# Three large SBUF regions of a fused attention, expert and MLP kernel start 64 bytes further on

### What is the reference?

```python
# 1. local attention: window of 16 to each side, plus one summary key and value per block of 32
k_sum = max over each block of k;  v_sum = mean over each block of v
scores = concat(mask(|i-j| < 16, scale * q @ k.T), scale * q @ k_sum.T + log(32))
x = softmax(scores) @ concat(v, v_sum)                     # then (B, S, 512)

# 2. four experts of causal attention (width 64), the best two of each token by x @ w_gate
for e in range(4):
    ye = softmax(causal(scale * (x@wq[e]) @ (x@wk[e]).T)) @ (x@wv[e]) @ wo[e]
    out += gate_weight[e] * ye

# 3. mixing of tokens at rank 32, then an MLP 512 -> 2048 -> 512
u = out + (out.T @ U @ V).T
result = u + relu(u @ w_ch1) @ w_ch2
```

### What does the change do?

A pad of 16 float32 numbers (64 bytes) per partition is allocated before the first region. `proj`, `expert` and `local`, and `x_tok` between the last two, start 64 bytes later in every partition. The tensors ahead of the pad stay where they are. Instructions, their order, their sizes and their waits are as before.

```diff
@@ -163,6 +163,7 @@
                 self.at += bytes_
                 return t
 
+        sb("pad", [P, 16], F32)
         proj = Region("proj", 48.25)
         win_hi = proj.place("win_hi", [P, KC, CIN], F32R)
         win_lo = proj.place("win_lo", [P, KC, CIN], F32R)
```

### Where does the old version spend its time?

How to read it: one execution, slowest core, us unless ns; L and a number is a source line. 1 busy time by engine, 2 the same in 40 slices (tenths; PEclk the granted TensorE clock), 3 DMA queues, 4 the chain that set the end, 5 groups by cost and what they waited for, 6 DMA issues and landing times.

```text
span 444.2 us, 8152 instructions
## 1 busy us (share of the span) xinstructions
PE 435.1 (98%) x3356; PEld 373.2 (84%) x3356; DVE 189.4 (43%) x416; ACT 163.2 (37%) x357; POOL 71.3 (16%) x78
## 2 busy tenths in 40 slices
PE   8899999999999999999999999999999999999997
PEld 6789988889899988889888888888888888888885
DVE  6676468884676476533444442210111111111110
ACT  2676147774773258752222222221111113111112
POOL 3378500000101407102333330000000000000000
PEclk9999999999999999999999999999999999999999
DMA  8975128603336153000324210001000002000002
GB/s 237 260 167 175 50 72 238 171 4 80 81 101 212 52 134 135 2 1 1 116 98 142 72 49 0 2 34 61 1 0 1 0 0 97 0 0 1 0 1 94
DMA packets 25349, 32.70 MB, mean 74 GB/s; under 512 B 14720, under 2 KB 14736, under 8 KB 25312
## 3 DMA queue, kind: packets, MB, share of 16 engines
q1 hardware_dynamic: 24656, 29.57, 23.1%
q0 software_dynamic: 656, 2.60, 1.8%
HBM read 25.87 MB, written 3.15 MB: 65 GB/s over the span
## 4 chain that ended last, share of the span: by engine, by line
PE 87%; ACT 4%; DVE 3%; DMA 2%; SPq 2%; issue 1%; DVEq 0%; ACTq 0%
PE ps L1061 21%; PE ps L1063 21%; PE ps L1062 21%; PE ps L1134 5%; PE ps L1115 4%; PE ps L1014 3%; PE ps L1043 2%; PE ps L1100 2%; PE ps L1027 2%; SPq L321 2%; PE ps L1102 2%; ACT probs L569 2%; DMA vT<-in_v_cols 1%; PE ps L1142 1%; ACT probs L529 1%; DVE neg_max L833 1%
## 5 line engine op out<-in xcount | busy, mean ns | idle before, releaser
L881 DVE SCALAR_TENSOR_TENSOR h_lo<-ps,h_hi 128x512 fp32r<-128x512 f32 x48 | 33.1, 691 | 139.4 <-ACT h_hi L608 139.1
L608 ACT ACTIVATE h_hi<-ps 128x512 fp32r<-128x512 f32 x48 | 28.8, 600 | 141.7 <-PE ps L1063 141.7
L1062 PE MATMUL ps<-h_lo,w2b_hi 128*128 128x512 f32 x156 | 61.0, 391 | 0.0
L1063 PE MATMUL ps<-h_hi,w2b_lo 128*128 128x512 f32 x156 | 60.9, 391 | 0.0
L1061 PE MATMUL ps<-h_hi,w2b_hi 128*128 128x512 f32 x156 | 60.8, 390 | 0.0
L1063 PE MATMUL ps<-y_hi,wf_lo 128*128 128x512 f32 x96 | 37.9, 395 | 0.0
L1061 PE MATMUL ps<-y_hi,wf_hi 128*128 128x512 f32 x96 | 37.8, 393 | 0.0
L1062 PE MATMUL ps<-y_lo,wf_hi 128*128 128x512 f32 x96 | 37.7, 393 | 0.0
L1061 PEld LDWEIGHTS ps<-h_hi,w2b_hi 128*128 128x128 f32 x156 | 29.3, 188 | 6.7
L1062 PEld LDWEIGHTS ps<-h_lo,w2b_hi 128*128 128x128 f32 x156 | 29.3, 188 | 6.5
L833 DVE TENSOR_REDUCE neg_max<-ps 128x1 f32<-128x768 f32 (+5 forms) x48 | 27.7, 619 | 16.4 <-ACT probs L569 8.4
(11 more groups left out here) (144 smaller groups left out, 862.7 us busy)
## 6 DMA issues: line engine op xcount, KB each, us to landing
v_win<-in_v_rows SPq DMA_DIRECT2D x24, 195.0 KB, 3.1
stage<-in_w_up SPq DMA_DIRECT2D x8, 512.0 KB, 3.9
w_stage<-in_w_down SPq DMA_DIRECT2D x16, 256.0 KB, 4.5
kT<-in_k_cols SPq DMA_DIRECT2D x8, 400.0 KB, 6.2
q_bd<-in_q_tiles SPq DMA_DIRECT2D x48, 64.0 KB, 3.9
vT<-in_v_cols SPq DMA_DIRECT2D x8, 384.0 KB, 6.4
q_b<-q_a SPq DMA_DIRECT2D x16, 192.0 KB, 3.3
out_t<-out_sb SPq DMA_DIRECT2D x11, 256.0 KB, 2.1
```

The costliest lines, as they stand in the source:

```text
L608: nc.scalar.activation(h_hi[:, n % 2, :], bank(4 + n % 2), ACT.Relu).then_inc(h_hi_made, 1)
L881: nc.vector.scalar_tensor_tensor(h_lo[:, n % 2, :], bank(4 + n % 2), 0.0, h_hi[:, n % 2, :], ALU.max, ALU.subtract).then_inc(h_ready, 1)
L1062: mm(out, w_hi, x_lo, start=False, stop=False, skip_group_check=True)
L1063: return mm(out, w_lo, x_hi, start=False, stop=stop, skip_group_check=True)
```

### How fast was the old version?

| | before |
|---|---|
| median of 3 runs | 446.42 us (445.81 to 446.92) |
| the profiled execution's own time | 445.96 us |
| its span | 444.2 us |
| PE busy | 435.1 us (98%) |
| PE weight loads busy | 373.2 us (84%) |
| VectorE, ScalarE, GpSimd busy | 189.4, 163.2, 71.3 us |
| granted TensorE clock | 1.00 over the whole span |
| bytes moved by DMA | 32.70 MB |

### What was expected?

TensorE, busy 98% of the span, was taken to bound the kernel. The likeliest sum of effects was nothing, with a few tenths of a us of scatter, giving 446.3 us, range 444.2 to 449.2 us.

### What happened to the run time?

The edit hardly moved the run time (+0.40%).

The change makes the kernel slower by about 0.4%: 448.00 us as the median of 20 runs (446.45 to 450.21) against 446.47 us of the kernel before in 20 runs (445.15 to 448.12). The ratio is 1.0040, with a 95% interval of 1.0026 to 1.0053. The medians lie 1.5 us apart and the means (448.21 and 446.47 us) 1.7 us, since the times of the changed kernel reach further up; the ratio stands for 1.8 us.

A forecast was written before the change was run, and what follows sets the result against it.

The forecast's parts named there:

- the clock has nothing to give: TensorE in the MLP: its granted clock is already 1.00, so no gain can come from the clock.
- no instruction, byte or wait is added: Whole kernel: the change can act only through the speed of single instructions whose operands lie in the moved regions.
- only TensorE's own pace can carry a loss in the MLP to the end: MLP: VectorE and ScalarE work 15% of the time and could lose tens of ns per instruction unseen.
- nothing: Whole kernel, likeliest case: no change beyond a few tenths of a us of scatter; 49% chance of staying within 0.3%.
- belong to the change from one accumulation to the next: MLP matmuls of y with wf: their extra 6 ns come from standing between two other accumulations, so they more likely stay.
- a displacement common to all three regions keeps their distances: The three moved regions: the same displacement for all keeps their distances to each other, supporting no change.
- a possible gain: MLP, y with wf: the move could remove 6 ns from 288 matmuls, 1.7 us; faster by over 0.3%: 24%.
- The strongest way to the other side: MLP: 6 ns more on 576 matmuls of h with w2a and w2b, 3.5 us, about 449.9 us; slower by over 0.3%: 27%.

### Why was the prediction wrong?

The prediction was 446.3 us, no measurable change; measured were 448.00 us against 446.47, 0.4% slower. It took it that the clock has nothing to give, that no instruction, byte or wait is added, and that only TensorE's own pace can carry a loss in the MLP to the end. That held: the clock stayed at 1.00, TensorE stayed busy without a pause in the MLP, and it did 218 matmuls in 50 us in place of 220. The tensors at issue are the MLP's input y, its folded first weights wf, its hidden activations h and its second weights w2; a period is one round of 18 matmuls, six of y with wf and twelve of h with w2.

The step that failed is the one from there to "nothing". It said that the 232 ns of the y matmuls against the 226 ns of the h matmuls belong to the change from one accumulation to the next and stay, and that a displacement common to all three regions keeps their distances. The distances between the regions were kept, but y, the MLP's input, lies outside them, and its distance to wf, w2 and h changed. The prediction saw that y stays and the weights move, and used it only for a possible gain.

**The main cause that was shown: the MLP's matmuls run slower because wf, w2 and h lie 64 bytes further from y.** The period of 18 matmuls in tiles 1 and 2 went from 4127 to 4160 ns, and the two tiles took 0.96 us more. With only these operands moved the period was 4160 ns and the kernel 0.18% slower (0.06 to 0.30%); with the regions moved but these operands put back the period was 4127 ns; with everything moved, y included, it was 4127 ns too. So the loss is one of relative, not absolute places. It is not chance either: the changed kernel's second profile gave the same lengths of both tiles to the ns. And the rows that were put down to the change of accumulation were an effect of placement: with the regions moved by 128 bytes, where y, wf, w2 and h start alike modulo 256 bytes, the period fell to 4080 ns, 226.7 ns for every matmul, and the kernel took 444.56 us against the 446.67 us of the kernel before beside it (ratio 0.9958).

The strongest way to the other side that the prediction named, 6 ns on every matmul of h with w2, had the right place but the wrong size: 3.5 us, where tiles 1 and 2 lost 0.96 us and tile 0 nothing (83.74 us against 83.72). In tile 0, where other products are mixed in, the change worked both ways: the rounds with a folding of weights between them went from 7009 to 7042 ns and those without, which alternate with them, from 4165 to 4124 ns. In tiles 1 and 2 the loss was not spread over all the matmuls of h; uneven gaps at the start of each period lasted for about sixteen matmuls instead of nine, which is 33 ns per period.

The second part of the loss was not foreseen at all. The measured loss is 1.5 us by the medians and 1.8 us by the ratio, and the MLP explains 0.96. The rest, 0.6 to 0.8 us, could come from the input phase, the time up to the start of matmul number 300 of the 3356: where the region with the destinations of keys, queries and value windows lay 64 bytes further on, it ended 0.85 us later on average (36.20 against 35.35 us, five and six profiles). That is a correlation over single profiles with a scatter of 0.5 us; the lone move of that region, 446.84 against 446.76 us with a stretch 0.57 us shorter from matmul number 300 on, points the same way and does not prove it. Not every run does: if the length of that stretch in the profile is set against the ratio, what is left ahead of it is 0.9 and 1.1 us for the changed kernel's two series, 0.75 us for the lone move and 0.35 us with wf, w2 and h put back, but -0.2 us with everything moved. So it is not shown that the place of these destinations costs anything. Why a transfer or its use should be slower there stays open: the commonest packet durations are the same in all kernels (85 ns for 2080 bytes, 18 ns for 256 bytes).

Two finer statements failed in the experiments. That the place of wf against y alone makes the loss was wrong: wf alone moved gave 4127 ns. That w2 and h alone make it was wrong as well: 4120 ns. Of these sets only all three moved together gave 4160 ns, h alone gave 4153 ns, and no simple sum gives 4160 from the parts; w2 alone, and wf with only one of the two others, were not tried. What the gaps in TensorE's queue are made of is not settled.

### What carries over to other kernels?

Where TensorE is the bound and long runs of matmuls differ by a few ns in their spacing, compare the places of the streamed operand and of the weights modulo 256 bytes, and try to start all of them alike: here a pad of 128 bytes brought the kernel from 446.67 to 444.56 us, while one of 64 bytes took it from 446.47 to 448.00 us. That is one kernel and displacements of 64 and 128 bytes only, so measure it again elsewhere. An edit that only shifts a tensor changes its distance to all tensors that stay, so it is not neutral, and an unrelated change of the layout can bring or take 0.4%. Divide the length of many periods of the timeline by their number before a small difference is put down to scatter: 33 ns in 4127 came out alike to the ns in three profiles, while the kernel's times scattered by 0.6 to 1.2 us.

### What did the runs show of the hardware that was not expected?

- Where the streamed operands and weights of all float32r matmuls of 128x512 in a period started alike modulo 256 bytes, these followed one another every 226.7 ns; with another distance it was 229 ns on average in a settled stretch (h moved alone), and before the change the six matmuls of y with wf were 224 to 238 ns apart, 232 on average.
- A disturbance outlasts its cause: before the change the h matmuls, alike with their weights, still had uneven gaps for three matmuls behind the y matmuls, after it for ten. With h alone moved the MLP even ran in two lasting patterns, 4147 ns per period at the end of tile 0 and 4153 ns in tiles 1 and 2, with the same distances modulo 256 bytes; why is open.
- The sequence of gaps repeated exactly. Three kernels with the same distances (before, everything moved, the regions moved and the MLP's operands put back) agree in the length of tiles 1 and 2 to the ns (71,500 and 73,993 ns), although tile 1 started up to 1.5 us apart in them.
- VectorE's subtractions that make `w2b_lo` took 1485 ns each before and 1010 ns after, and GpSimd's `w_lo` 2469 and 2747 ns. That is 6.2 us less for these thirteen subtractions on VectorE, off the path that sets the end, and the kernel was slower all the same. It is not the place of their own tensors: with wf alone moved, which none of them touches, they took 1015 and 2740 ns. The cause is open.
